# Expert layers on units of 512 tokens, with the two matmul stages interleaved by chunk

**Trace summary.** One profiled execution on the slowest core, in us unless ns is written; L12 is line 12 of the kernel. 1 busy time (PEld: TensorE's weight loads), 2 busy tenths in 40 slices (PEclk: granted clock), 3 DMA queues, 4 the chain that ended last, 5 costly groups with the idle time before them and its releaser, 6 DMA issues. The chain is left out here.

```text
span 2361.7 us, 55985 instructions
## 1 busy us (share of the span) xinstructions
PE 2230.4 (94%) x15678; PEld 2075.8 (88%) x15678; DVE 1851.1 (78%) x4187; ACT 1233.8 (52%) x2380; POOL 1638.6 (69%) x1677
## 2 busy tenths in 40 slices
PE   7999999999998984899999999995789999999998
PEld 5888888888886984799999999995789999999997
DVE  3888888888887669777777777777977777777775
ACT  2111111111110226877777777774777787878775
POOL 1999999999997123267666676764127777777775
PEclk8999999999999556999999999998899999999999
DMA  3111111111110224011111111114101111111111
GB/s 105 45 53 50 47 53 50 48 52 50 53 50 25 89 111 142 11 38 38 43 40 43 41 40 43 38 43 139 26 15 42 41 42 43 40 42 43 41 42 27
DMA packets 95450, 119.44 MB, mean 51 GB/s; under 512 B 14640, under 2 KB 81203, under 8 KB 95284
## 3 DMA queue, kind: packets, MB, share of 16 engines
q1 hardware_dynamic: 76788, 81.72, 11.5%
q0 software_dynamic: 18624, 37.30, 6.3%
HBM read 82.41 MB, written 37.46 MB: 51 GB/s over the span
## 5 line engine op out<-in xcount | busy, mean ns | idle before, releaser
L322 ACT ACTIVATE uparts<-us 128x540 fp32r<-128x540 f32 x64 | 41.9, 654 | 589.2 <-PE bank L351 463.8
L1044 POOL DMA_INDIRECT out<-orow,idx x194 | 257.2, 1326 | 101.0 <-issue 56.9
L1034 POOL DMA_INDIRECT xg_a<-token_rows,pick x194 | 200.1, 1031 | 161.9 <-issue 109.5
L1010 POOL TENSOR_TENSOR w2s_a<-w_whole,w2s_a 128x1024 fp32r<-128x1024 f32 x97 | 233.6, 2409 | 110.0 <-DVE w2s_a L1186 108.8
L1034 POOL DMA_INDIRECT xg_b<-slot_rows,pick x194 | 190.4, 981 | 147.2 <-SPq L1013 80.9
L1201 DVE SCALAR_TENSOR_TENSOR ht_a<-bank,ht_a 128x512 fp32r<-128x512 f32 x388 | 249.1, 683 | 52.6 <-ACT ht_a L1162 52.6
L1201 DVE SCALAR_TENSOR_TENSOR ht_b<-bank,ht_b 128x512 fp32r<-128x512 f32 x388 | 248.7, 683 | 0.7 <-ACT ht_b L1162 0.6
L414 DVE TENSOR_TENSOR tmp<-bank,consts 90x512 f32<-90x512 f32 (+1 forms) x320 | 197.0, 616 | 51.2 <-POOL yb L498 38.2
L1077 PE MATMUL bank<-ht_a,w2s_a 128*128 128x256 f32 x776 | 228.1, 294 | 0.0
L1077 PE MATMUL bank<-ht_b,w2s_b 128*128 128x256 f32 x776 | 227.2, 293 | 0.0
L497 POOL TENSOR_TENSOR side<-tmp 90x256 f32<-90x256 f32 (+1 forms) x320 | 212.3, 664 | 18.0 <-DVE tmp L416 13.5
(11 more groups left out here) (193 smaller groups left out, 7396.6 us busy)
## 6 DMA issues: line engine op xcount, KB each, us to landing
slot_rows<-srow SPq DMA_DIRECT2D x49, 258.0 KB, 3.1
us<-xc SPq DMA_DIRECT2D x64, 180.0 KB, 2.4
vs<-vc SPq DMA_DIRECT2D x64, 180.0 KB, 2.3
xe<-xc SPq DMA_DIRECT2D x64, 180.0 KB, 2.3
token_rows<-arow SPq DMA_DIRECT2D x18, 640.0 KB, 2.9
raw_a<-w1a SPq DMA_DIRECT2D x8, 512.0 KB, 7.4
w_whole<-w2a SPq DMA_DIRECT2D x8, 512.0 KB, 7.5
raw_b<-w1b SPq DMA_DIRECT2D x8, 512.0 KB, 7.5
```

Source lines behind the costliest of these rows:

```text
L322: nc.scalar.activation(uparts[:, r, 0].rearrange("p s n -> p (s n)"), us[:, r].rearrange("p s n -> p (s n)"), ACT.Copy).then_inc(u_hi, 1)
L1010: ops.tensor_tensor(w2s[:, r, 1, :], w2_whole[:, bass.ds(at, FF)], w2s[:, r, 0, :].bitcast(F32), ALU.subtract).then_inc(w2_staged, 1)
L1034: nc.gpsimd.indirect_dma_start(xg[:, 2 * r + c, :], None, source, bass.IndirectOffsetOnAxis(ap=pick[:, 2 * g + c:2 * g + c + 1].bitcast(U3 ...
L1044: nc.gpsimd.indirect_dma_start(target, bass.IndirectOffsetOnAxis(ap=idx2[:, 2 * r + c:2 * r + c + 1].bitcast(U32), axis=0), orow[:, 2 * r ...
```

**Starting point.**

| What | Value |
|---|---|
| time, median of 3 runs | 2366.82 us |
| profiled execution, its own time / its span | 2363.83 us / 2361.7 us |
| busy share of the span | PE 94%, PEld 88%, DVE 78%, ACT 52%, POOL 69% |
| 1000 to 1400 us (layer a) | PE busy 400.00 of 400.00 us, DVE 308.51, ACT 293.57, POOL 277.74; granted clock 1.00 |
| 1680 to 2300 us (routing's end, layer b) | PE busy 612.25 of 620.00 us, DVE 492.66, ACT 495.31, POOL 410.43; granted clock 0.99 |
| 850 to 900 us (routing for a) | PE busy 30.46 of 50.00 us, DVE 34.17, ACT 18.92, POOL 17.43; granted clock 0.50 |

**Reference program.**

```python
def _moe_ref(x, w_gate, w1, w2):                     # layer a; N, D, E, F = 22912, 128, 8, 1024
    logits = x @ w_gate
    expert_idx = np.argmax(logits, axis=1)
    logits_shift = logits - logits.max(-1, keepdims=True)
    probs = np.exp(logits_shift)
    probs /= probs.sum(-1, keepdims=True) + 1e-09
    gate_w = probs[np.arange(N), expert_idx]
    for e in range(E):
        mask = expert_idx == e
        ...
        h = np.maximum(x[mask] @ w1[e], 0.0)
        out[mask] = gate_w[mask, None] * (h @ w2[e])
# layer b (_moe2_ref) is the same, times sigmoid(x @ w_output_gate)[mask, e]
```

**Modification.** Slots are laid out as 41 units of 512 ("quads"), each of one expert, and 15 units of 256 ("singles"), 56 units in place of 97 groups. Routing computes how many quads and singles each expert has. In `mixture` a quad's matmuls have 512 columns, one hidden chunk fills one PSUM bank, and the hidden buffer `ht` is no longer doubled. TensorE alternates, chunk by chunk, layer 1 of unit i and layer 2 of unit i-1. Staging of w2's high part moves from VectorE to ScalarE. The gate chain of layer a is cut into nine parts, which VectorE does between its chunks.

```diff
+QUADS = (-(-NTOK // 256) - E) // 2
+SINGLES = PAIRS_FILLED - 2 * QUADS
+UNITS = QUADS + SINGLES
+SETS = QUADS + (SINGLES + 1) // 2
...
 # route, VectorE: each link() waits for the operation before
-            link(V.tensor_scalar(e8i["pad_i"][:, :], e8i["cnt_i"][:, :], 8, 8, ALU.logical_shift_right,
-                                 ALU.logical_shift_left))
-            link(V.tensor_copy(e8["padded"][:, :], e8i["pad_i"][:, :]))
-            link(V.tensor_tensor_scan(e8["ends"][:, :], e8["eight1"][:, :], e8["padded"][:, :], 0.0,
+            link(V.tensor_scalar(e8i["pairs_i"][:, :], e8i["cnt_i"][:, :], 8, None, ALU.logical_shift_right))
+            V.tensor_copy(e8["pairs"][:, :], e8i["pairs_i"][:, :])
+            link(V.tensor_scalar(e8i["quads_i"][:, :], e8i["pairs_i"][:, :], 1, None, ALU.logical_shift_right))
+            link(V.tensor_copy(e8["quads"][:, :], e8i["quads_i"][:, :]))
+            link(V.tensor_tensor_scan(e8["quad_ends"][:, :], e8["eight1"][:, :], e8["quads"][:, :], 0.0,
                                       ALU.mult, ALU.add))
...
+            link(V.scalar_tensor_tensor(mine, slots, 0.0, per_expert["more"], ALU.is_ge, ALU.mult))
+            link(V.tensor_tensor(shift, mine, per_expert["offset"], ALU.add))
+            link(V.tensor_tensor(slots, slots, shift, ALU.add))
             link(V.tensor_tensor(mine, slots, member[:, 0:nq, :], ALU.mult))
...
+def tiles_of(u):
+    return 4 if quad(u) else 2
+def groups_before(u):
+    return 8 * u if quad(u) else 8 * QUADS + 4 * (u - QUADS)
+def set_of(u):
+    return u if quad(u) else QUADS + (u - QUADS) // 2
...
-    xt = sb(f"xt_{tag}", [P, 2, 2, 256], F32R, stack=stack)
+    xt = sb(f"xt_{tag}", [P, 2, 2, 512], F32R, stack=stack)
-    ht = sb(f"ht_{tag}", [P, 2, 2, FC * 256], F32R, stack=stack)
-    yt = sb(f"yt_{tag}", [P, 2, 256], stack=stack)
+    ht = sb(f"ht_{tag}", [P, 2, FC * 512], F32R, stack=stack)
+    yt = sb(f"yt_{tag}", [P, 2, 512], stack=stack)
...
 # TensorE
+            def layer1(u, g, r):
+                if g == 0:
+                    pe.wait_ge(x_kept, u + 1)
+                    pe.wait_ge(w1_staged, 2 * u + 2)
+                wait(pe, hid_lo, groups_before(u) + g - 3)
+                per = 1 if quad(u) else 2
+                n = 512 // per
+                for h in range(per):
+                    f = g * per + h
+                    mm = product(bank[:, g % 4, h * n:(h + 1) * n], [w1s[:, r, a, f * P:(f + 1) * P] for a in range(2)],
+                                 [xt[:, r, a, 0:n] for a in range(2)], True, True)
+                mm.then_inc(hid_done, 1)
+
+            def layer2(u, g, r):
+                if g == 0:
+                    pe.wait_ge(w2_staged, u + 1)
+                    wait(pe, y_kept, u)
+                pe.wait_ge(hid_lo, groups_before(u) + g + 1)
...
+                mm.then_inc(hid_read, 1)
+
+            def turn_rows(u, r):
+
+                pe.wait_ge(y_kept, u + 1)
+                if first:
+                    wait(pe, rows_ready, set_of(u))
+                else:
+                    wait(pe, rows_ready, u - 1)
...
             def body(i, half, r):
-                if on(i, 0):
-                    layer1(i, r)
-                if on(i, -1):
-                    turn(i + 1, half + r, 1 - r)
...
-                if on(i, 1):
-                    layer2(i - 1, 1 - r)
+                groups = 8 if quad(i) else 4
+                behind = 8 if not isinstance(i, int) or quad(i - 1) else 4
+                for g in range(groups):
+                    if on(i, 0):
+                        layer1(i, g, r)
+                    if on(i, 1):
+                        for k in range(g * behind // groups, (g + 1) * behind // groups):
+                            layer2(i - 1, k, 1 - r)
+                    if g == 0 and on(i, 2):
+                        turn_rows(i - 2, r)
+                    if g == 2 and on(i, -1):
+                        turn(i + 1, half + r, 1 - r)
...
 # ScalarE
+            def keep_hidden(u, g):
+                act.wait_ge(hid_done, groups_before(u) + g + 1)
+                if isinstance(u, int) and u == 0:
+                    pass
+                elif quad(u):
+                    act.wait_ge(hid_read, groups_before(u - 1) + g + 1)
+                else:
+                    act.wait_ge(hid_read, groups_before(u - 1) + (g + 1) * (2 if quad(u - 1) else 1))
+                nc.scalar.activation(ht[:, 0, 512 * g:512 * g + 512], bank[:, g % 4, :],
+                                     ACT.Relu).then_inc(hid_hi, 1)
+
+            def keep_y(u, r):
+                n = P * tiles_of(u)
+                act.wait_ge(hid_read, groups_before(u + 1))
+                wait(act, rows_turned, u - 1)
+                nc.scalar.activation(yt[:, r, 0:n], bank[:, 5, 0:n], ACT.Copy).then_inc(y_kept, 1)
...
+                if on(i, 2):
+                    keep_y(i - 2, r)
+                for g in range(groups):
+                    if on(i, 0):
+                        keep_hidden(i, g)
+                    if g == 0 and on(i, 0):
+                        stage_w2(i, r)
+                    if g == 1 and on(i, -1):
+                        stage_w1(i + 1, 1 - r, 0)
+                    if g == groups // 2 and on(i, -1):
+                        keep_x(i + 1, 1 - r)
+                    if g == groups // 2 and on(i, 2):
+                        if not first:
+                            keep_rows(i - 2, half - 1, r)
+                        elif closes_set(i - 2):
+                            exps(i - 2)
+                    if g == groups - 2 and on(i, -1):
+                        stage_w1(i + 1, 1 - r, 1)
...
 # VectorE; choose(8, u) ends with the product into srow and rows_ready
+            AT = {8: {1: (0,), 2: (1,), 3: (2,), 4: (3,), 5: (4,), 6: (5,), 7: (6, 7, 8)},
+                  4: {1: (0, 1), 2: (2, 3), 3: (4, 5, 6, 7, 8)}}
...
+                groups = 8 if quad(i) else 4
+                for g in range(groups):
+                    if on(i, 0):
+                        keep_hidden(i, g)
+                    if not first and g == 1 and on(i, 0):
+                        split_w2(dve, V, i, r)
+                    if g == groups // 2 and on(i, -1):
+                        keep_x(i + 1, 1 - r)
+                    if first and on(i, 2) and closes_set(i - 2):
+                        for part in AT[groups].get(g, ()):
+                            choose(part, i - 2)
```

More of the change, by code:

```diff
@@ L75, in dft_tables @@
     t["iota_e"] = np.tile(E - np.arange(E), (P, 1))
-    t["iota_t"] = np.tile(256 * np.arange(T2), (P, 1))
     return t
@@ L796, in route @@
     based = keep[:, :, 0:nq]
-    slots, mine = (w[:, 0:NE].rearrange("p (q e) -> p q e", e=E) for w in whole[0:2])
+    slots, mine, shift = (w[:, 0:NE].rearrange("p (q e) -> p q e", e=E) for w in whole)
     cols = {k: sb(f"{k}_{tag}", [P, Q], stack=stack) for k in ("slot_f", "row_f", "less_row", "tile_f", "value")}
     ints = {k: sb(f"{k}_{tag}", [P, Q], I32, stack=stack) for k in ("slot_i", "row_i", "tile_i")}
[L800 to L803, removed]
+    e8 = {k: sb(f"{k}_{tag}", [P, E], stack=stack) for k in (
+        "eight1", "pairs", "quads", "quad_ends", "quad_starts", "until", "since", "taken", "less_lim", "singles",
+        "single_ends", "single_starts", "offset", "beyond", "more")}
+    e8i = {k: sb(f"{k}_{tag}", [P, E], I32, stack=stack) for k in ("cnt_i", "pairs_i", "quads_i")}
+    cmp = sb(f"cmp_{tag}", [P, UNITS, E], stack=stack)
+    ex_f = sb(f"ex_f_{tag}", [P, UNITS], stack=stack)
     NSTEP = nq // UNR
@@ L900, in _ @@
+            V.tensor_tensor(e8["more"][:, :], e8["beyond"][:, :], e8["offset"][:, :], ALU.subtract)
             for c in range(4):
@@ L943, in _, with quad, first_tile, tiles_in @@
                 V.tensor_tensor(dest[:, :], far[:, :], late[:, :], ALU.add)
+def quad(u):
+    return not isinstance(u, int) or u < QUADS
+def tiles_of(u):
+    return 4 if quad(u) else 2
+def first_tile(u):
+    return 4 * u if quad(u) else 4 * QUADS + 2 * (u - QUADS)
+def groups_before(u):
+    return 8 * u if quad(u) else 8 * QUADS + 4 * (u - QUADS)
+def tiles_in(u, half):
+    if isinstance(u, int):
+        return sum(tiles_of(k) for k in range(u, -1, -2))
+    return 4 * half + 4
+def set_of(u):
+    return u if quad(u) else QUADS + (u - QUADS) // 2
+def closes_set(u):
+    return quad(u) or (u - QUADS) % 2 == 1 or u == UNITS - 1
 def mixture(nc, sem, sb, stack, tag, bank, weights, const, gate_s, member, pick, dest, expert_at, source,
@@ L955, in mixture @@
     names = ("turned", "x_hi", "x_kept", "w1_staged", "w2_hi", "w2_staged", "hid_done", "hid_hi", "hid_lo",
[L956 to L959, removed]
+             "hid_read", "y_kept", "rows_turned", "shifted", "exped", "chain", "rows", "issued", "padding")
+    (turned, x_hi, x_kept, w1_staged, w2_hi, w2_staged, hid_done, hid_hi, hid_lo, hid_read, y_kept,
+     rows_turned, shifted, exped, chain, rows_ready, issued, padding_out) = (
         sem(f"m_{n}_{tag}") for n in names)
```

(130 more changed lines are left out.)

164 lines of the change are left out of this document (111 added, 53 removed).

**Effect.** The kernel now needs 5.7% more time.

The kernel with the change takes 2500.76 us (median of 4 runs, 2498.61 to 2502.18) against 2366.36 us before (4 runs): 134.4 us more. The ratio is 1.0568, with a 95% interval of 1.0549 to 1.0586. The profiled execution has a span of 2500.1 us, against 2361.7.

What follows compares the result with a forecast made beforehand. TensorE was taken as the bound in both expert layers. First layer +40 us, second about 0, single units +27 and routings +12 twice sum to about +90: 2455 us predicted, range 2375 to 2535.

Steps and rivals of the forecast that it cites:

- The gain from wider matmuls: Expert matmuls in both layers: 512 columns for two of 256, so 512 tokens fall from 11.52 to 10.24 to 10.88 us.
- The waits at the unit's end: 512-token unit boundaries: layer 1 waits for w1's staging until T + 0.6, layer 2 for y until T + 1.6; about 1.0 us lost.
- The gate chain's tail in the first layer: Gate chain's last parts come after VectorE's last chunk, so the turn of rows waits another 0.95 us.
- First layer, 512-token units: Units take 13.6 to 14.2 us against 12.92; times 41 units, about +40 us.
- Second layer: 512-token units there, without the gate chain's last wait: about 0 change.
- 256-token units: Single units, limited by ScalarE's three stagings for half the tokens, lose about 0.9 us each: 30 units, +27 us.
- The routings: Each gets 12 more tiny VectorE operations, up to 2.27 us each, and three passes over all slots: about +12 us, twice.
- The rival: Boundary waits hidden, 82 units gain up to 1.28 us each, less 51 us for singles and routing: 2313 us; faster 0.18.

**Why the prediction came out right, and which terms were off.**

The main cause, shown: at the end of every 512-token unit TensorE waits for work that stands too late in ScalarE's and VectorE's queues. With the second copy of w1 moved three chunks ahead, the copy of y put ahead of the unit's last Relu, and the gate chain's tail moved one chunk ahead, and nothing else changed (in the 256-token units only the copy of y moved), the kernel took 2422.75 us instead of 2500.76: 78.0 of the 134.4 us that the change cost. A 512-token unit then took 12.83 and 12.21 us in the two layers, in place of 14.10 and 12.93, and less than two groups before (12.92 and 12.37). So the order of these three items is the whole loss of the 512-token units. Why they came to stand in the way, that each Relu now waits for the second-layer matmul of its chunk, is read from the code and from ScalarE's idle time (34.4 us of 100 ahead of the Relu, 1.1 before); no run put the separate stages or the doubled hidden buffer back.

- **The gain from wider matmuls.** The prediction took between 0.64 and 1.28 us for 512 tokens. It is at the low edge: 256-column matmuls started 0.120 us apart, 512-column ones start 0.226 us apart, so 48 pairs save 48 x (0.240 - 0.226) = 0.67 us.
- **The waits at the unit's end.** The prediction had layer 1 of the next unit start 0.6 us after the unit's end T, and layer 2 at T + 1.6, about 1.0 us lost. The trace has T + 0.74 and T + 1.72, in the order that was foreseen: w1's copy, last Relu, y. Moving w1's copy alone brought the kernel to 2481.15 us, 0.25 us a unit, because y became the wait. The chain, not the single wait, is the cost.
- **The gate chain's tail in the first layer.** The prediction had 0.95 us a unit, the trace 0.46 and 0.60 us by turns. Moving the tail alone brought 2474.11 us, all of it in the first layer (14.10 to 13.45 us a unit), the second unchanged.
- **First layer, 512-token units: forecast 13.6 to 14.2 us against 12.92, +40 us in all.** Measured 14.10, 41 x 1.18 = +48 us. That the sum came so near is partly luck: the tail was put about 0.4 us too high, and slower restarts of TensorE (below) and longer turns, about 0.3 us a unit, were not in the sum.
- **Second layer, forecast about 0: this term failed.** Measured 12.93 against 12.37 us, 41 x 0.56 = +23 us. By the prediction's own terms a unit comes to 10.24 to 10.88 + 1.4 + 1.0 = 12.64 to 13.28 us, which holds the 12.93. What was wrong is the pace that it was set against: 12.92 us, two groups of the first layer, where the second layer's own rows give 2 x 6.19 us. There a group's turns took 0.35 us (1904.12 to 1904.47) against 0.62 in the first layer (1105.21 to 1105.83). One group of the second layer before, from one first layer-1 matmul to the next:

```profile
1901.24 0.28 PE L1077 MATMUL bank<-xt_b,w1s_b 128*128 128x256 f32 x1
...
1907.42 0.28 PE L1077 MATMUL bank<-xt_b,w1s_b 128*128 128x256 f32 x1
```

- **256-token units, forecast +27 us, measured +42 us** (15 x (8.22 - 6.46) and 15 x (7.26 - 6.19)). The cause that the prediction named, ScalarE's three stagings, was not borne out: with one staging a unit given back to VectorE, beside the three moves, the kernel took 2422.48 us against 2422.75, and no unit was shorter. They wait for the next unit's rows, 8.1 and 11.0 us in the two layers, and in the first layer for the gate chain's tail, 11.8 us from 1585 to 1711 us. With the rows turned and kept and w1 staged earlier in these units the second layer's fell from 7.21 to 6.80 us, and the kernel took 2421.28 us. In the first layer the units without the gate chain's wait fell from 7.35 to 6.48 us, about the pace before, and those with it rose from mostly 9.26 to 10.57: the wait grew to 2.3 us, and behind it the granted clock fell to 0.50. That the tail's place in the order is the rest of the excess there is likely, but not shown.
- **The routings, forecast +12 us each, measured +13.8 and +12.9 us.** The prediction gave no split. In the first routing VectorE's chain up to its first operation on the tiles (`row_one`) took 10.0 us more. Three of the 12 extra small operations ran beside GpSimd's work and took about 2.3 us each, nine ran behind it and took 0.16 to 0.17 us; the three passes over all slots took 1.66 us each. Against these 13.4 us, two passes that had run beside GpSimd's work before, wholly or in part, 3.75 and 2.91 us, took 1.66 us behind it. Of the rest 2.5 us are the first unit, which waits for four gathered tiles of rows in place of two: 9.3 us against 6.8.

Together: 48 + 23 + 42 + 27 = 140 us in the four terms, against 138.4 us between the spans; the prediction had 40 + 0 + 27 + 24, about +90, and its range, 2375 to 2535 us, holds 2500.76. Of the miss, about 23 us are the second layer's pace and 15 the 256-token units. The rival, 2313 us with all boundary waits hidden, supposed the full 1.28 us of saving. With the three moves nearly all those waits were gone, and a 512-token unit was only 0.09 and 0.16 us faster than two groups before: the saving of 0.67 us was still mostly used up, by 0.24 to 0.30 us for y and by slower restarts (below). What was left above the kernel before, 58.8 us (2422.75 against 2363.99 beside it), is the 256-token units, about 46 us by their steps, and the routings, 27 us, less about 10 us that the 512-token units then gained.

**What to carry to other kernels.**

When two matmul stages are interleaved and a buffer is no longer doubled, the copies of a chunk follow its matmuls one by one, and those at the end of a unit are on the path to the next. Write down, from the end of a unit, which items stand in each helper engine's queue before the one that the next matmul needs, and put that one first. A row of waits names only the last of such a chain: removing it hands the wait to the next item, so change the order of all of them in one run, and look at each layer, since one edit here helped one and slowed the other (12.93 to 12.20 us, and 14.10 to 14.39). Take the pace before of each layer from its own rows: the one borrowed here was 23 us of the miss. Before counting on wider matmuls, read the start-to-start time of the narrow ones: one wide matmul for two saves what a matmul takes beyond its columns, once, here 13 of 240 ns.

**What was not expected of the hardware.**

- The time of a float32r matmul beyond its columns hardly depends on their number: 0.120 us for 256 columns, 0.226 for 512, 13 ns above 256 / 2.4 GHz and 512 / 2.4 GHz, with the clock granted in full. The Trainium skill (TensorE: Matmul & The Clock Gate, section "Wait — 56ns, not 53.3ns?") has about 2.5 ns for this fixed cost; the starts measured here put it at 13 ns.
- The first 512-column matmul after a wait or after float32 turns is followed by the next only after 0.30 to 0.34 us (1219.36 to 1219.70, 1221.14 to 1221.46, with the three moves), 0.09 us more than the 0.226. A unit with four such places loses 0.4 us. In the kernel before, one such place a group cost 0.08 us (1105.83 to 1106.03).
- Operations on 8 elements took 2.1 to 2.4 us on VectorE while GpSimd did its eight subtractions for w1's rest (892.82 us on, 20.60 us), and 0.16 to 0.17 us behind them; a 128x1440 operation with two inputs took 3.75 us beside such work (before) and 1.66 us behind it (after). The Trainium skill (SBUF — State Buffer, section "SBUF: two separate sides") says that VectorE and GpSimd share a pair of ports, which the one that starts first holds for its whole operation while the other waits, and that this holds for VectorE operations in a two-port mode or with two SBUF inputs. The stretch to about the length of one GpSimd operation (20.60 / 8 = 2.6 us) agrees with it; which of the eight small operations meet the condition is not shown, and no run here took GpSimd's work away.
- TensorE's granted clock fell to 0.50 (1.2 GHz) from 1604 to 1606 us in the kernel with rows and w1 earlier in the 256-token units, after TensorE had stood 2.27 us for the gate chain, and 256-column matmuls started 0.21 us apart there instead of 0.12. A wait that is only handed on can so cost more than its own length.
